# Compact state, shorter inverse norms and a new order in attention; a later third expert load

**Profile.** How to read it: one execution, slowest core, us unless ns; L and a number is a source line. 1 busy time by engine, 2 the same in 40 slices (tenths; PEclk the granted TensorE clock), 3 DMA queues, 4 the chain that set the end, 5 groups by cost and what they waited for, 6 DMA issues and landing times. The chain is left out here.

```text
span 1053.1 us, 23791 instructions
## 1 busy us (share of the span) xinstructions
PE 954.0 (91%) x8819; PEld 816.8 (78%) x8820; DVE 597.0 (57%) x1121; ACT 490.2 (47%) x874; POOL 287.3 (27%) x263
## 2 busy tenths in 40 slices
PE   5689999999999699999999999999961499999996
PEld 3578888888888588888888888888850388888986
DVE  6567777777776376544545445454446145445443
ACT  3466666666667465434434444344330133333332
POOL 5656666666654000000000000000000122322322
PEclk9889999999999999999999999999995699999999
DMA  5112233223211589466675675756549977771260
GB/s 146 47 47 77 78 77 77 78 78 74 64 34 33 152 281 309 173 250 210 209 239 179 229 242 206 244 205 213 214 153 388 341 265 277 267 276 38 73 230 13
DMA packets 97271, 178.69 MB, mean 170 GB/s; under 512 B 7866, under 2 KB 66546, under 8 KB 97200
## 3 DMA queue, kind: packets, MB, share of 16 engines
q1 hardware_dynamic: 93968, 170.33, 48.4%
q0 software_dynamic: 2944, 6.75, 1.9%
q10 hardware_dynamic: 288, 0.61, 0.2%
HBM read 111.14 MB, written 68.92 MB: 171 GB/s over the span
## 5 line engine op out<-in xcount | busy, mean ns | idle before, releaser
L963 DVE TENSOR_TENSOR g<-r 128x512 f32<-128x512 f32 x96 | 66.4, 692 | 177.1 <-ACT r L901 176.8
L901 ACT ACTIVATE r<-bank_d 128x512 f32<-128x512 f32 x96 | 57.4, 598 | 211.1 <-PE bank_d L1012 211.1
L1365 POOL MEMSET xg<- 128x393 f32 x1 | 0.4, 427 | 453.6 <-POOLq L756 453.6
L1010 PE MATMUL bank_d<-xh,wi_l 128*128 128x512 f32 x288 | 114.8, 399 | 8.3 <-DVE wi_l L945 8.3
L1010 PE MATMUL bank_d<-gh,wo_l 128*128 128x512 f32 x288 | 112.9, 392 | 0.0
L1011 PE MATMUL bank_d<-xl,wi_h 128*128 128x512 f32 x288 | 112.8, 392 | 0.0
L1012 PE MATMUL bank_d<-xh,wi_h 128*128 128x512 f32 x288 | 112.6, 391 | 0.0
L1011 PE MATMUL bank_d<-gl,wo_h 128*128 128x512 f32 x288 | 112.3, 390 | 0.0
L1012 PE MATMUL bank_d<-gh,wo_h 128*128 128x512 f32 x288 | 112.2, 390 | 0.0
L335 ACT ACTIVATE P<-bank_a 128x512 f16<-128x512 f32 x120 | 66.8, 600 | 86.1 <-PE bank_a L612 86.1
L465 DVE TENSOR_TENSOR yh<-bank_a,ch 128x512 f16<-128x512 f32 x144 | 92.4, 682 | 21.8 <-PE bank_a L594 21.8
(11 more groups left out here) (184 smaller groups left out, 2178.2 us busy)
## 6 DMA issues: line engine op xcount, KB each, us to landing
er<-w SPq DMA_DIRECT2D x48, 512.0 KB, 5.2
w_high<-eh SPq DMA_DIRECT2D x48, 512.0 KB, 2.7
w_low<-el SPq DMA_DIRECT2D x48, 512.0 KB, 3.9
w1h<-w_high SPq DMA_DIRECT2D x8, 1536.0 KB, 7.2
w1l<-w_low SPq DMA_DIRECT2D x8, 1536.0 KB, 10.6
w2h<-w_high SPq DMA_DIRECT2D x8, 1536.0 KB, 15.0
w2l<-w_low SPq DMA_DIRECT2D x8, 1536.0 KB, 18.8
x_rows<-row SPq DMA_DIRECT2D x24, 196.5 KB, 3.3
```

The lines of the kernel that those rows point to most:

```text
L901: nc.scalar.activation(r[:, f % 2], bank[:, f % 4, :], ACT.Relu).then_inc(r_done, 1)
L963: nc.vector.tensor_tensor(g[:, f % 2], r[:, f % 2], r[:, f % 2], ALU.mult).then_inc(g_done, 1)
L1010: mm(dst, al, bh, start=first, stop=False)
```

**Old kernel.**

- median of 3 runs: 1052.78 us
- profiled execution, its own time: 1054.95 us
- profiled execution, span: 1053.1 us
- mean granted TensorE clock: 0.965
- TensorE busy: 954.0 us (91%)
- VectorE busy: 597.0 us (57%)
- ScalarE busy: 490.2 us (47%)
- GpSimd busy: 287.3 us (27%)

**Computes.**

```python
# attention: B, H, S, D = 4, 8, 768, 48
k_n = k / (np.linalg.norm(k, axis=-1, keepdims=True) + 1e-06)
for t in range(S):
    y[:, :, t] = einsum('bhd,bhde->bhe', q[:, :, t], state)
    v_old = einsum('bhde,bhd->bhe', state, k_n[:, :, t])
    state = state + beta_t * einsum('bhd,bhe->bhde', k_n[:, :, t], v[:, :, t] - v_old)
# dense: x is (3072, 384), w_in (384, 2048), w_out (2048, 384)
x = (np.maximum(x @ w_in, 0) ** 2) @ w_out
# experts: 8 of 384 -> 1024 -> 384
do_compute = x @ w_skip > 0
e_idx = np.argmax(x[do_compute] @ w_gate, axis=1)      # gate_w: softmax weight of the choice
y[mask] = gate_w[mask, None] * (np.maximum(xc[mask] @ w1[e], 0.0) @ w2[e])   # for each e
out[do_compute] = xc + y
```

**Patch.** The state holds one 48x48 block per head: the heads of a pair lie at rows 0 to 47 and 64 to 111. The products with it are made per head on parts of the array, and the mask of the state update becomes a copy. The key-state product goes through its heads in two turns with a wait between them. The inverse norm takes four operations in place of six. The order of work is another on all four engines. In the expert stage the third expert's load is issued after the first two experts have been signalled as ready.

```diff
# inverse norms, VectorE (roots: activation(..., ACT.Sqrt, bias=1e-30, scale=0.25))
-                nc.vector.tensor_scalar(nrm[:, 2, :], nrm[:, 1, :], 1e-30, None, ALU.max).then_inc(newton, 1)
-                nc.vector.reciprocal(inv, nrm[:, 2, :]).then_inc(newton, 1)
-                nc.vector.tensor_tensor(inv, inv, nrm[:, 0, :], ALU.mult).then_inc(newton, 1)
-                nc.vector.tensor_tensor(inv, inv, nrm[:, 2, :], ALU.add).then_inc(newton, 1)
-                nc.vector.tensor_scalar(nrm[:, 2, :], inv, 0.5, 1e-6, ALU.mult, ALU.add).then_inc(newton, 1)
+                nc.vector.reciprocal(inv, nrm[:, 1, :]).then_inc(newton, 1)
+                nc.vector.scalar_tensor_tensor(inv, nrm[:, 0, :], 0.25, inv, ALU.mult, ALU.mult).then_inc(newton, 1)
+                nc.vector.scalar_tensor_tensor(nrm[:, 2, :], inv, 1e-6, nrm[:, 1, :], ALU.add, ALU.add).then_inc(newton, 1)
                 nc.vector.reciprocal(inv, nrm[:, 2, :]).then_inc(norm_done, 1)
# state, VectorE
-                    nc.vector.tensor_tensor(heads(stn, g, PAIRS), bank[:, 6 + g, 0:DM]..., wide(own, PAIRS), ALU.mult).then_inc(stn_out, 1)
+                    nc.vector.tensor_copy(heads(stn, g, PAIRS), bank[:, 6 + g, 0:PAIRS * D]...).then_inc(stn_out, 1)
# order of VectorE in a step
                 merge(t, 1)
-                gram(t + 1, 0)
+                norms(t + 2)
                 merge(t, 2)
                 resid(t - 1)
+                gram(t + 1, 0)
+                solved(t - 1)
                 merge(t, 3)
                 gram(t + 1, 1)
-                solved(t - 1)
-                norms(t + 2)
+                state(t - 1)
                 merge(t, 4)
                 gram(t + 1, 2)
+                gram(t + 1, 3)
                 base(t + 1, 0)
-                state(t - 1)
-                gram(t + 1, 3)
                 merge(t, 5)
+                base(t + 1, 1)
                 inverse_norms(t + 2)
-                base(t + 1, 1)
+                r0(t)
                 merge(t, 6)
-                r0(t)
# key-state product, TensorE
-                for g in range(G):
-                    if s >= 1:
-                        pe.wait_ge(o_out, s * G - G + g + 1)
...
+                if s >= 1:
+                    pe.wait_ge(o_out, s * G)
...
+                for turn in range(2):
+                    if turn:
+                        pe.wait_ge(ks_half, s + 1)
                     for a in range(PAIRS):
-                        last = mm(bank[:, 6 + g, 96 * a:96 * a + 96], kqT[:, u, PAIRS * g + a, 1, :], st[:, u, PAIRS * g + a, :, 0:D], start=True, stop=True)
-                    last.then_inc(ks_ready, 1)
+                        for g in range(G):
+                            hh = g ^ turn
+                            h, rows = 2 * a + hh, slice(HALF * hh, HALF * hh + D)
+                            last = mm(bank[:, 6 + g, D * h:D * h + D], kqT[rows, u, PAIRS * g + a, 1, :], st[rows, u, PAIRS * g + a, :], start=True, stop=True)
+                            if a == PAIRS - 1 and turn:
+                                last.then_inc(ks_ready, 1)
+                    if not turn:
+                        last.then_inc(ks_half, 1)
# state update, TensorE
-                        last = mm(bank[:, 6 + g, 96 * a:96 * a + 96], kst[:, s % 2, PAIRS * g + a].rearrange("p h d -> p (h d)"),
-                                  x1[:, DM * g + 96 * a:DM * g + 96 * a + 96], start=True, stop=True)
+                        for hh in range(2):
+                            h = 2 * a + hh
+                            last = mm(bank[HALF * hh:HALF * hh + D, 6 + g, D * a:D * a + D], kst[:, s % 2, H * g + h, :],
+                                      x1[:, DM * g + D * h:DM * g + D * h + D], start=True, stop=True)
# state output, TensorE
-                    mm(bank[:, 6 + g, C * a:C * a + C], st[:, s % 2, PAIRS * g + a].rearrange("p h d -> p (h d)"), qT[:, PAIRS * g + a, :],
-                       start=a == 0, stop=False, skip_group_check=True)
+                    for hh in range(2):
+                        rows = slice(HALF * hh, HALF * hh + D)
+                        mm(bank[rows, 6 + g, C * a:C * a + C], st[rows, s % 2, PAIRS * g + a, :], qT[rows, PAIRS * g + a, :],
+                           start=a == 0, stop=False, skip_group_check=True)
# order of TensorE in a step
-                merge_y(t, 2)
                 ax(t - 1)
+                gram(t + 1, 0)
                 merge_p(t, 2)
+                apply_inverse(t - 1, r1h, r1h_out, x1_ready)
+                gram(t + 1, 1)
                 merge_y(t, 3)
-                gram(t + 1, 1)
-                apply_inverse(t - 1, r1h, r1h_out, x1_ready)
+                state(t - 1)
                 merge_p(t, 3)
+                merge_y(t, 4)
                 gram(t + 1, 2)
-                merge_y(t, 4)
-                state(t - 1)
+                out_state(t - 1, 0)
                 merge_p(t, 4)
                 gram(t + 1, 3)
                 merge_y(t, 5)
-                out_state(t - 1, 0)
+                out(t - 1, 0)
+                base(t + 1, 0)
                 out_state(t - 1, 1)
-                base(t + 1, 0)
                 merge_p(t, 5)
-                out(t - 1, 0)
-                merge_y(t, 6)
                 out(t - 1, 1)
                 base(t + 1, 1)
+                ks(t)
+                merge_y(t, 6)
+                merge_y(t + 1, 1)
                 merge_p(t, 6)
-                ks(t)
                 kT(t + 2, 0)
-                merge_y(t + 1, 1)
+                merge_p(t + 1, 1)
+                apply_inverse(t, r0h, r0h_out, x0_ready)
                 kT(t + 2, 1)
-                apply_inverse(t, r0h, r0h_out, x0_ready)
-                merge_p(t + 1, 1)
-                gram(t + 2, 0)
+                merge_y(t + 1, 2)
# experts, SyncE
             for e in range(BUFS - 1):
                 load(e)
-            sp.wait_ge(gathered, 16)
-            load(BUFS - 1)
             for e in range(NE):
+                if e == BUFS - 1:
+                    sp.wait_ge(gathered, 16)
+                    load(e)
...
                 sp.wait_ge(w_loaded[e % BUFS], 64 * (e // BUFS) + 64)
                 sp.sem_inc(w_ready, 1)
```

More of the change, by code:

```diff
@@ L60, in attention @@
     ALU, ACT, AX = mybir.AluOpType, mybir.ActivationFunctionType, mybir.AxisListType
-    ident, own = cf[:, 0:128], cf[:, 512:608]
+    ident = cf[:, 0:128]
     with ExitStack() as ctx:
@@ L77, in attention @@
         kb = sb("kb", [128, G * PAIRS, 2, HALF])
-        kst = sb("kst", [128, 2, G * PAIRS, 2, HALF])
+        kst = sb("kst", [128, 2, G * H, D])
         spare = sb("spare_a", [128, G * H])
+        tiny = sb("tiny", [128, 1])
         bv = sb("bv", [128, G * DM])
@@ L88, in attention @@
         yh = sb("yh", [128, MERGES, G * H, 128], f16)
-        st = sb("st", [128, 2, G * PAIRS, 2, HALF])
-        stn = sb("stn", [128, G * PAIRS, 2 * D])
+        st = sb("st", [128, 2, G * PAIRS, D])
+        stn = sb("stn", [128, G * PAIRS, D])
         r0s = sb("r0s", [128, G * DM])
@@ L107, in attention @@
             sem(n) for n in ("ah_done", "al_done", "base_done", "baseT_ready", "baseT_out"))
-        pool_set_up, low_set_up, high_set_up = sem("pool_set_up"), sem("low_set_up"), sem("high_set_up")
+        pool_set_up, low_set_up, high_set_up, tiny_set_up = sem("pool_set_up"), sem("low_set_up"), sem("high_set_up"), sem("tiny_set_up")
         y_ready, yh_out, p_ready, p_out, pt_ready, pt_out = (sem(n) for n in ("y_ready", "yh_out", "p_ready", "p_out", "pt_ready", "pt_out"))
-        ks_ready, r0s_out, r0h_out = (sem(n) for n in ("ks_ready", "r0s_out", "r0h_out"))
+        ks_half, ks_ready, r0s_out, r0h_out = (sem(n) for n in ("ks_half", "ks_ready", "r0s_out", "r0h_out"))
         x0_ready, x0_out, ax_ready, r1h_out = (sem(n) for n in ("x0_ready", "x0_out", "ax_ready", "r1h_out"))
@@ L146, in held @@
         def held(s, g):
-            return heads(st[:, s % 2], g, PAIRS)[:, :, :, 0:D]
+            return heads(st[:, s % 2], g, PAIRS)
         block = ctx.enter_context(nc.Block())
@@ L230, in normalised @@
             def normalised(s, dst):
-                return nc.gpsimd.tensor_tensor(dst[:, :, :, 0:D], kraw[:, s % 3, :].rearrange("p (a h d) -> p a h d", h=2, d=D),
+                return nc.gpsimd.tensor_tensor(dst, kraw[:, s % 3, :].rearrange("p (a h d) -> p a h d", h=2, d=D),
                                                per_head(nrm[:, 3 + s % 2, :]), ALU.mult)
@@ L239, in keys @@
                     pool.wait_ge(kT_ready, s * 4)
-                normalised(s, kn).then_inc(kn_done, 1)
+                normalised(s, kn[:, :, :, 0:D]).then_inc(kn_done, 1)
                 pool.wait_ge(kn_done, s + 1)
@@ L248, in state_keys @@
                     pool.wait_ge(st_ready, (s - 1) * G)
-                normalised(s, kst[:, s % 2]).then_inc(kst_done, 1)
+                normalised(s, kst[:, s % 2].rearrange("p (a h) d -> p a h d", h=2)).then_inc(kst_done, 1)
             def values(s):
```

(97 more changed lines are left out.)

**Forecast.** The prediction took TensorE's own work to bound attention and the experts once started. From 1052.8 us it took 10 for the experts' start and added 1 for attention: about 1043.5 us, range 1030 to 1055.

**After the run.** The edit cost 3.3% of the run time.

The changed kernel took 1087.64 us (median of 4 runs, 1084.25 to 1090.72), against 1053.0 us for the kernel before (median of 4 runs): a ratio of 1.033, 95% interval 1.0312 to 1.0349. It is 3.3% slower.

What follows compares the result with a forecast made beforehand.

Steps and rivals of the forecast that it cites:

- TensorE is nearly full in every step, so its own price decides.: Attention: TensorE's product prices set the step time, +0.5 us per step, +6 us over twelve steps.
- The prices: Attention, per step: key-state product 2.9 us plus 0.2 wait against 2.00; state update and output about 1.7 each against 2.0.
- The new wait for VectorE, named as the strongest way to the slow side: Attention: residual ahead of the mask, TensorE waits about 1.2 us more in each of twelve steps: 1063 us; slower 0.12.
- VectorE and GpSimd lose work, but this reaches the end only through TensorE's waits.: Attention: their saved work counts only through TensorE's waits, the largest, ahead of the P products, 9.5 us in all.
- The new order should recover about 5 us of waits.: Attention: the new placing of Gram products should recover about 5 us of TensorE's waits for VectorE and GpSimd.
- Experts: the first product starts 11 us earlier, and everything behind it is TensorE's own work.: Expert start: first product near 819.8 instead of 830.89 us, 11 us less, about 1 perhaps given back; counted as 10 us.

**Why the prediction was wrong.**

A time of 1043.5 us was forecast, 1030 to 1055, with 10 us gained in the expert stage and 1 us lost in attention. Measured were 1087.64 us; the part up to the dense layer lost 36.7 us and the part behind it gained 0.8.

**The main cause is the key-state product in its compact form, 16 products on 48 rows in two turns: behind it TensorE's granted clock falls to half.** In the changed kernel this happens in each of ten steps, for about 7 us at 1.2 in place of 2.4 GHz. With that product alone made full again (and the state stored in full for it) the kernel took 1048.3 us, 39.4 us less, and the clock held in the regular steps. With the full state for all three products, in the new order, it took 1054.5 us, and the clock held too. With the key-state product alone made compact in that kernel it took 1082.3 us, 27.8 us more, and the clock fell in eight of ten steps.

Not all of it is the clock. A step took 26.9 us before, 27.8 in the new order with the full state, 27.1 with update and output compact, and 30.7 with the key-state product compact too. Of these last 3.6 us an estimated 2.4 are the clock: a fixed place in the step comes 10.1 us behind the start of the product in the changed kernel, and 7.7 us in a step of the kernel with this product alone compact, with the same wait, in which the clock did not fall. Most of the rest is the product's length (2.25 us against 1.98) and the wait for residuals that start later.

Step by step:

- *"TensorE is nearly full in every step, so its own price decides."* This step of the prediction failed. The prices were taken from rows at full clock (1.00 in the windows of that part of the trace), and it was taken for granted that the new products would run, and leave the others running, at that clock. They did not: about 7 us of each step ran at half of it.
- *The prices, taken together, were too high, not too low.* The key-state product was put at 3.1 us with its inner wait; it took 2.25 us, since 16 of its 32 weight loads took 1.00 us (0.063 each) where 0.091 each was borrowed from the Gram products. The state update was put at 1.7 and took 0.92; the state output was put at 1.7 and took 2 x 1.08. Together that is 5.33 us per step against 2.00 + 2.00 + 2.03 before, 0.7 us less, where 0.5 us more was forecast. A price list of durations could not show the main loss: it fell on what stands behind the product, such as the merge layer that went from 0.64 to 1.18 us.
- *The new wait for VectorE, named as the strongest way to the slow side, came as described*: 1.29 us per step against the 1.2 forecast. But its price was not 14 us of waiting. With the residual put back behind the mask the kernel took 1068.4 us, and with the wait filled by products that nobody uses 1066.4 us (one execution). Both halve the stretches and leave them in five of ten steps. So in the changed kernel the wait makes the fall longer and more frequent, and with it costs about 20 us; with a full key-state product about 1.1 us of waiting in the same place cost no clock at all.
- *VectorE and GpSimd lose work, but this reaches the end only through TensorE's waits.* The work did fall, VectorE's busy time from 597.0 to 574.9 us and GpSimd's from 287.3 to 278.5; what that gave by itself no run shows.
- *The new order should recover about 5 us of waits.* Wrong. With the later expert load alone the kernel took 1049.3 us; with the new order and the shorter inverse norms added, and the state still full, 1054.5, so they cost 5.3 us. A step took 27.8 us there (seven steps from 85.02 to 279.57, by the starts of the squares' reduction) against 26.9 before. The wait ahead of the P products fell from 9.5 to 2.8 us, in the changed kernel, but the one ahead of the Y products rose from 0.9 to 15.9.
- *Experts: the first product starts 11 us earlier, and everything behind it is TensorE's own work.* The first half is right: 37.8 us behind the dense layer in place of 48.7. The second half failed. From its first expert product to the end the kernel needed 1088.9 - 856.58 = 232.3 us, against 222.2 before, so 10.1 of 10.9 us came back. The third load is now issued behind a wait for the second expert's weights, and the third slot already needs it: TensorE waited 4.23 us for it and restarted at half clock. With this edit alone the kernel took 1049.3 us, 0.26% faster. The forecast had not looked up how soon the third expert's weights are used.

The Trainium skill (TensorE: Matmul & The Clock Gate, "What's actually happening") says that the gate goes by how busy the array has been lately. The trace agrees that the clock falls and returns with what went before, but it narrows the word busy: with the wait filled, the records show a product in flight for 4.00 of 4.00 us, and the granted clock was 0.57 there. The same page ("Why this matters for your kernels") counsels against long idle gaps between bursts of matmuls, longer than the waits in these steps. The trace agrees as far as a wait of about 1.1 us did no harm behind full products; but behind compact ones the clock fell with no gap at all, which that advice does not foresee.

What stays open: which part of the compact form does it. The 48 rows, the doubled number of products and the two turns with a wait between them changed together, and no run parts them. That a product reads 48 rows is not enough by itself: the compact output product does so too, and the clock held with it. Open too is why a stretch has 3.4 us withheld in the changed kernel and 1.7 us with the key-state product alone compact, though the wait is the same 1.29 us in both, and whether that product alone would make the clock fall without the wait. Whether it keeps the clock in another place of the step was not tried.

**What to carry to other kernels.**

Before a full-height product is cut into products on part of the rows, ask what the granted clock does behind it; its own duration may be fine (2.25 us for 2.00) while the products of the next 7 us take up to about twice theirs (0.64 to 1.18 us for one merge layer). So read the clock by windows, step against step, before any sum of durations. And where a transfer is put off to free an engine that waits behind its issue, look up when its data is first used, since a head start can be given back there (here 10.1 of 10.9 us were).

**What was not expected of the hardware.**

- TensorE ran at half clock with products in flight without a break by the records (4.00 of 4.00 us busy, clock 0.57), from some 0.6 us behind 16 float32 products on 48 of 128 rows that took 2.25 us.
- The 16 products of 128x48 for the state update took 0.92 us where 8 of 128x128 took 2.0; but 16 products of 48x128 for the key-state product took 2.25 us where 8 of 128x128 took 2.00. The Trainium skill (TensorE: Matmul & The Clock Gate, "Part 3: Packing small matmuls — row/col tiling") offers such tiles as the cure for an array that sits mostly idle. In this case the narrower weights paid in the update, and the cut in rows did not: the output product, cut in both, took 2 x 1.08 us against 2.03.
- In the new order with the full state the kernel took 1054.5 us. Update and output made compact there saved 6.3 us (1048.3), and the key-state product made compact there cost 27.8 us (1082.3).
